# Three input slots instead of four, twelve early weight slabs, and all decay tables on one queue

### What does this kernel compute?

```python
batch, n_heads, seq, head_dim = (4, 8, 576, 64)
scores = scale * np.matmul(q, k.transpose(0, 1, 3, 2))
gamma = 1.0 - 2.0 ** (-5.0 - np.arange(H, dtype=np.float32))
Dmat = np.where(rel >= 0, gamma[:, None, None] ** rel[None, :, :], 0.0)
attn_out = np.matmul(scores * Dmat[None, :, :, :], v)
x = attn_out.transpose(0, 2, 1, 3).reshape(2304, 512)
h = x @ w_in                                      # 512 -> 2048
g = np.where(h >= 1, h, np.where(h <= -1, 0.0, (h + 1) ** 2 / 4.0))
x = g @ w_out                                     # 2048 -> 512
out = ((x @ w_a) * (x @ w_b)) @ w_out2            # 512 -> 1536 -> 512
```

### Which lines change?

The number of input slots goes from four to three, and the number of weight slabs that fit beside the first stage from ten to twelve. The tables of decays of the four pairs of heads, 193.5 KB each, are all issued by ScalarE's queue at the start; before, ScalarE's queue issued the first and SyncE's queue the others, one behind each of the units 0 to 2. The first three slabs of w1 are issued behind the loads of units 9, 11 and 13; before, one was issued behind unit 12 and the rest after the last unit.

```diff
-SLOTS = 4
+SLOTS = 3
 EARLY = 3
-W1A = 10
+W1A = 12
...
             for n in range(UNITS):
                 load_unit(n)
-                if n < PAIRS - 1:
-                    sp.dma_start(decays[:, n + 1, :], decays_c[:, n + 1, :]).then_inc(decays_loaded[n + 1], 16)
-                if n == 12:
-                    load_w1(0)
-            for f in range(1, W1A):
+                if n in (9, 11, 13):
+                    load_w1((n - 9) // 2)
+            for f in range(EARLY, W1A):
                 load_w1(f)
...
-            act.dma_start(decays[:, 0, :], decays_c[:, 0, :]).then_inc(decays_loaded[0], 16)
+            for p in range(PAIRS):
+                act.dma_start(decays[:, p, :], decays_c[:, p, :]).then_inc(decays_loaded[p], 16)
             for n in range(1, UNITS):
```

### What did one profiled run look like?

How to read it: one execution, slowest core, us unless ns; L and a number is a source line. 1 busy time by engine, 2 the same in 40 slices (tenths; PEclk the granted TensorE clock), 3 DMA queues, 4 the chain that set the end, 5 groups by cost and what they waited for, 6 DMA issues and landing times.

```text
span 912.7 us, 12087 instructions
## 1 busy us (share of the span) xinstructions
PE 902.3 (99%) x5160; PEld 766.0 (84%) x5160; DVE 348.2 (38%) x565; ACT 285.0 (31%) x476; POOL 36.7 (4%) x54
## 2 busy tenths in 40 slices
PE   7999999999999999999999999999999999999998
PEld 6998888888899888888888888888899888888886
DVE  4686655434445433546653213111222311131112
ACT  1245454333445333535542112111211211121111
POOL 4550000000000000000000000000000000000000
PEclk9999999999999999999999999999999999999999
DMA  9996000000000000013330000100010000010001
GB/s 344 313 357 236 1 0 1 1 1 1 1 1 1 1 1 1 1 69 105 104 104 1 0 1 10 38 1 0 1 47 2 24 0 1 1 47 0 1 1 46
DMA packets 20053, 42.46 MB, mean 47 GB/s; under 512 B 1568, under 2 KB 12320, under 8 KB 20000
## 3 DMA queue, kind: packets, MB, share of 16 engines
q1 hardware_dynamic: 19856, 41.50, 13.1%
q10 hardware_dynamic: 144, 0.20, 0.1%
HBM read 36.97 MB, written 4.72 MB: 46 GB/s over the span
## 4 chain that ended last, share of the span: by engine, by line
PE 98%; DMA 1%; DVE 0%; ACT 0%; POOL 0%; issue 0%; SPq 0%; POOLq 0%
PE score_b L386 5%; PE score_a L386 5%; PE score_b L385 5%; PE score_a L385 5%; PE score_a L384 5%; PE score_b L384 5%; PE score_a L332 4%; PE kv_b L349 4%; PE score_a L333 4%; PE kv_b L350 4%; PE score_b L333 4%; PE score_a L334 4%; PE ret_b L350 4%; PE score_b L332 4%; PE ret_b L349 4%; PE ret_b L351 4%
## 5 line engine op out<-in xcount | busy, mean ns | idle before, releaser
L501 DVE TENSOR_TENSOR gate_w<-relu_s,relu_r 128x512 f32<-128x512 f32 (+1 forms) x80 | 51.1, 639 | 131.6 <-ACT relu_r L613 131.6
L385 PE MATMUL score_b<-xl,w_all 128*128 128x512 f32 (+1 forms) x240 | 88.3, 368 | 0.0
L386 PE MATMUL score_b<-xh,w_all 128*128 128x512 f32 (+1 forms) x240 | 88.3, 368 | 0.0
L385 PE MATMUL score_a<-xl,w_all 128*128 128x512 f32 (+1 forms) x240 | 88.3, 368 | 0.0
L386 PE MATMUL score_a<-xh,w_all 128*128 128x512 f32 (+1 forms) x240 | 88.3, 368 | 0.0
L384 PE MATMUL score_a<-xh,w_all 128*128 128x512 f32 (+1 forms) x240 | 88.2, 368 | 0.0
L384 PE MATMUL score_b<-xh,w_all 128*128 128x512 f32 (+1 forms) x240 | 88.2, 368 | 0.0
L622 ACT ACTIVATE gh<-gated 128x512 fp32r<-128x512 f32 (+1 forms) x80 | 47.2, 590 | 105.0 <-DVE gated L504 105.0
L530 DVE TENSOR_TENSOR gated<-score_a,relu_s 128x512 f32<-128x512 f32 (+1 forms) x30 | 19.1, 638 | 156.9 <-ACT relu_s L642 156.9
L510 DVE TENSOR_TENSOR gl<-gated,gh 128x512 fp32r<-128x512 f32 (+1 forms) x80 | 51.1, 638 | 50.8 <-ACT gh L622 50.6
L530 DVE TENSOR_TENSOR gated<-score_b,relu_s 128x512 f32<-128x512 f32 (+1 forms) x30 | 19.1, 637 | 126.6 <-ACT relu_s L642 126.6
(11 more groups left out here) (107 smaller groups left out, 1930.4 us busy)
## 6 DMA issues: line engine op xcount, KB each, us to landing
kq<-k_q SPq DMA_DIRECT2D x16, 576.0 KB, 6.4
w_raw<-w SPq DMA_DIRECT2D x12, 768.0 KB, 4.2
kvt<-kv_tok SPq DMA_DIRECT2D x16, 512.0 KB, 5.7
w1a_raw<-w SPq DMA_DIRECT2D x10, 512.0 KB, 9.8
out<-x_all SPq DMA_DIRECT2D x18, 256.0 KB, 3.0
w1b_raw<-w SPq DMA_DIRECT2D x6, 512.0 KB, 5.8
decays<-decays_c SPq DMA_DIRECT2D x3, 193.5 KB, 6.7
vtail<-v_tail SPq DMA_DIRECT2D x16, 32.0 KB, 5.5
```

The lines of the kernel that those rows point to most:

```text
L385: pe.matmul(o, w2_slab(f, 0)[:, at], xl[:, k, 0:WIDTHS[t]], start=False, stop=False)
L386: mm = pe.matmul(o, w2_slab(f, 1)[:, at], xh[:, k, 0:WIDTHS[t]], start=False, stop=(k == KT - 1))
L501: nc.vector.tensor_tensor(gate_w[:, 0:WIDTHS[t]], relu_s[:, 0:WIDTHS[t]], relu_r[:, 0:WIDTHS[t]], ALU.add).then_inc(gatew_ready, 1)
```

### What were the times without the change?

| | before |
|---|---|
| median of three runs | 913.92 us |
| the profiled execution's own time | 915.21 us |
| its span in the trace | 912.7 us |
| TensorE (PE) busy | 902.3 us, 99% |
| VectorE (DVE), ScalarE (ACT), GpSimd (POOL) busy | 348.2, 285.0, 36.7 us |
| TensorE's part of the chain that ended last | 98% |
| the DMA engines over the span | 42.46 MB, mean 47 GB/s |
| kvt, kq, w1a slabs: median from issue to landing | 5.7, 6.4, 9.8 us |

### What was expected?

TensorE was taken to set the time, with only its gaps in the first 75 us mattering. Decays +1.0, missing slot +1.5 and slabs +2 summed to +4.5 us: 918.5 us, range 915.5 to 923.

### Did it help?

Change in run time: +0.74%.

The changed kernel takes 920.28 us, the median of five runs (919.37 to 922.73), against 913.35 us for the kernel before in the same runs (913.03 to 915.21). The ratio is 1.0074, with a 95% interval of 1.0058 to 1.0089: 6.9 us slower. The profiled execution took 922.37 us, with a span of 920.3 us; the spans of the other executions lie between 917.2 and 920.9 us, so the trace shows one at the long side of the spread; so does the trace before, whose execution took 915.21 us, the longest of its five.

The account below looks back on a forecast made before the run.

Parts of the forecast that it names:

- What bounds the kernel: TensorE, busy 902.3 of 912.7 us; the change costs or saves only by gaps on it in the first 75 us.
- The loop through the kvt slot: Before unit 9: three slots leave 4.6 us for kvt's transfer, median landing 4.9 us; five units make about +1.5 us.
- The slabs between the loads: From unit 9 on: two units and a slab take 7.3 us at 390 GB/s against TensorE's 7.44; +2 us.
- Nothing is given back: Earlier w1 slabs and the larger w1a remove no TensorE wait, so no time is saved.
- The decays: At the start: extra 0.58 MB beside the first load, up to 1.5 us at 390 GB/s; taken as +1.0 us.
- The sum: Whole kernel: 1.0 + 1.5 + 2 = +4.5 us; chance of slower 0.80.
- The way to the other side: Less queued ahead, kvt lands in 4.2 us, decays hide: stays at 914 us; chance of within 0.2% 0.15.

### Why was the prediction right, and which terms were off?

Some names first. A unit is one pair of heads of one batch element, 3.72 us of TensorE's work. Its key_values multiplies the keys, decayed by GpSimd, with the values; its inner multiplies the scores with the values and is the last to read kvt, the buffer of keys and values by token. A slab is 512 KB of the weights of the first feed-forward layer; the first relu, ScalarE's first work on that layer's results, marks the end of the stage.

The kernel became 6.9 us slower (920.28 against 913.35 us), and the main cause is the fourth buffer slot that was taken from kvt. Three slots for everything, alone, cost 7.6 us (921.07 against 913.45 us). Three slots for the keys and queries with four left for kvt cost nothing that could be measured (913.91 against 913.53 us, ratio 1.0002, 0.9993 to 1.0011). Both kernels left the decays, the slabs and the number of early slabs as before, so the step between them is the kvt slot, the 32 KB vtail that goes with it included. Three slots for kvt with four for the keys and queries wasn't run.

- **What bounds the kernel.** The prediction said that TensorE sets the time and that only gaps on it in the first 75 us could matter. That was right: the first relu started 7.6 us later, and the whole span is 7.6 us longer. It didn't reckon with the clock. TensorE's busy time grew by 2.8 of the 7.6 us; 1.5 us of this are one unit that ran at half clock behind two gaps of 1.54 and 0.80 us.
- **The loop through the kvt slot.** The prediction said that a kvt with three slots has 4.6 us from its issue to its landing, and that landings of 4.2 to 5.9 us would overrun this and cost about 1.5 us in units 4 to 9. The mechanism was right: with three slots alone the chain of waits runs GpSimd's keys, key_values, inner, the issue of the kvt two units on, 4.47 us of transfer, and GpSimd again. The size varies by execution: from unit 2 to unit 9 the kernels with three slots took 27.32, 27.97, 28.86 and 26.30 us (three slots alone, slabs put back, decays as before, and the changed kernel), 26.06 before; 1.3, 1.9, 2.8 and 0.2 us lost. Their mean is 1.6 us. That the forecast term is met so closely is partly luck: it takes a median excess of 0.3 us five times although a turn spans two units, and the single executions scatter from 0.2 to 2.8 us. What made the gaps were single transfers over the budget (5.0 and 5.1 us with three slots alone, gaps of 0.47 and 0.41 us), not the median.
- **The slabs between the loads.** The prediction put +2 us on the three slabs behind units 9, 11 and 13, since two units and a slab take most of a turn at 390 GB/s (its 2.8 MB are 7.2 us, where it says 7.3; this changes nothing). The term was mis-sized. From unit 9 to 15 the changed kernel took 28.38 us against 22.34, 6.0 us more, and with the decays as before 26.21 us, 3.9 us more. With three slots and the slabs in their old order the same stretch took 24.45 and 24.78 us in two kernels, so 2.1 to 2.4 us of this are the slot and the one slab that was there before, and the new places add 1.8 to 3.6 us. The price behind the first slab was a kq that landed 8.3 us after its issue and a kvt 7.2 us after it, where the unit in front of them had 6.1 and 4.6 us, and a spell at half clock behind the two gaps that this made. The same slabs with four slots cost 1.2 us in all (914.61 us), so the slabs' bytes cost little as long as the fourth slot is there as a reserve.
- **"Nothing is given back."** The prediction said that the earlier slabs remove no wait of TensorE. That holds for four slots and was wrong for three. With three slots and the slabs in their old order the last kvt is issued 5.2 us later, slab 1 behind it lands late, ScalarE waits for it in front of a copy that TensorE needs, and the stretch from the last key_values to the first relu took 11.42 us instead of 5.66 in one such kernel (a gap of 2.73 us, then half clock) and 7.19 us in the other (a gap of 1.07 us, full clock). With the slabs moved it takes 5.65 us. So the slabs' move repairs part of what the slot costs: three slots took 921.07 us without it and 918.36 us with it. Two executions of the former, with a mean clock of 1.000, took 918.62 and 918.71 us, so the repair may be worth most where the clock falls; they have no trace, and this isn't shown. To put the slabs back into the changed kernel did not help (921.81 us).
- **The decays.** The prediction put +1.0 us on four decay tables beside the first load, by their 0.58 MB at 390 GB/s. Alone they cost 1.7 us (915.11 against 913.45 us, ratio 1.0019, 1.0010 to 1.0029). In the changed kernel the gaps in front of the first two key_values were 0.55 and 0.49 us, and kvt of unit 1 landed in 8.6 us against 7.1. That alone is about the forecast. The slow first matmuls also lasted longer (unit 0's key_values take 1.12 us in every trace, as later where the clock is 0.50, and 0.69 us at 1.00): 14 matmuls of unit 0's second product (across) took 1.43 us at 15.80 us, where 13 of them took 0.92 us at 14.97 us before. In the changed kernel unit 2 was 1.3 us late. This reading is small because the trace before was itself a late one: in the five traces with the decays as before unit 2's key_values start at 15.46, 15.61, 15.93, 16.64 and 17.09 us, and in the three with all tables on ScalarE's queue at 17.36, 18.28 and 18.42 us. The means are 1.9 us apart, which fits the 1.7 us of the medians; how much of it is the gaps and how much the longer slow phase, these traces don't separate. The Trainium skill, page "DMA: Bandwidth & Descriptors", section "Issuing engines are not separate DMA queues", says that transfers issued from different engines run on the same 16 DMA engines and interleave. These rows agree: the tables on ScalarE's queue took time from the loads on SyncE's.
- **The sum.** By medians it is +7.6 us for the slots, -2.7 us for the slabs' places with three slots, and +1.9 us for the decays on top (920.28 against 918.36 us, measured on different occasions; +1.7 us alone): +6.8 us against +4.5 us forecast. The last step is not clear of noise (1.0058 to 1.0089 against 1.0039 to 1.0066). The direction, the place and the loop were right. The split was not: the missing slot alone cost 7.6 us where the forecast had 1.5 for units 4 to 9, the slabs' places gave back 2.7 us where it had +2, and the decays cost 1.7 us where it had 1.0. The forecast missed the half clock, and the wait at the end of the stage that the slabs' move removes. The slot's term is 6.1 us too small and the slabs' 4.7 us too large, and that they nearly cancel is luck.
- **The way to the other side** that the prediction named was that fewer queued loads would make kvt land sooner, inside the 4.6 us. For a stretch it came true: in units 3 to 9 of the changed kernel kvt landed in 3.7 to 4.6 us, all inside the budget, and only 0.2 us was lost there. It did not hold where slabs stood between the loads (7.2 and 6.3 us behind the first), nor in every execution, and the decays at the start did not hide.

What stays open: which part of the loss in units 9 to 15 is due to the order and which to the spread from execution to execution, since each kernel has one trace; and how much of the first slab's delay is its bytes and how much its place ahead of unit 10's kq. A slab behind that kq wasn't run. The twelve early slabs instead of ten were never run apart from the rest; the three slots gave room for them, and the changed kernel's trace shows no wait of ScalarE for any w1a slab. With three slots and the slabs in their old order, the decays and the twelve slabs together added 0.7 us (921.81 against 921.07 us), which is within the noise.

### What carries over to other kernels?

Count the budget of each buffer by its own loop: from the instruction that frees the slot to the one that needs the next data, less the engines' work in between, against the landing time under load in the trace. Here kvt had 4.6 us with three slots and one more unit of 3.72 us with four, for landings of 4 to 7 us. What counts is the slow landings, not the median. kq, freed earlier, could give up its slot at no measured cost. And where a queue is in order, a late load also delays all that is queued behind it: look at the end of the stage, where a weight load behind the last unit can stall the next stage.

### What did the runs show of the hardware that was not expected?

- TensorE's granted clock fell to 0.50 (1.2 GHz) behind gaps that were short in themselves: 1.54 and 0.80 us, with 1.4 us of work between them (48.85 to 50.27 us), in the changed kernel, and 2.73 us in the kernel with three slots alone. The clock stayed low for some 3 us in the first (from 51 into the microsecond from 54) and for some 6 us in the second (from 70 into the microsecond from 76), while TensorE worked again. Other traces had gaps of 1.43 and 1.29 us nine microseconds apart and no lower clock in their stretches. In the changed kernel with the slabs put back, a single gap of 1.54 us (up to 12.96 us) was followed by 0.50 from 14 to 16 us, 0.65 in the microseconds on both sides, and another of 1.51 us (up to 34.75 us) by 1.00 throughout. So a gap of 1.5 us can go either way here; what decides it, these runs don't show.
- This widens the spread. The three-slot kernel ranged over 918.62 to 924.12 us and its executions with the lowest mean clock (0.996) took 922.01 and 924.12 us, those with 1.000 took 918.62 and 918.71 us. The kernel before stayed within 912.75 and 914.51 us beside it.
